# Attention and two expert mixtures on one core: VectorE takes low parts of the second expert, W2 pieces move to another queue, row stores wait

### What is the reference?

```python
# q, k, v: (2, 8, 768, 64); proj: (64, 6); x becomes (1536, 512)
attn = softmax(where(same_bucket(q, k, proj), q @ k.T / 8, -1e9)) @ v
x = attn.transpose(0, 2, 1, 3).reshape(1536, 512)

# mixture 0: 8 experts, w1 (8, 512, 1024), w2 (8, 1024, 512), top 2 of noisy logits
noisy = x @ w_gate + log1p(exp(x @ w_noise)) * noise
for e in range(8):
    for k in range(2):
        mask = top2[:, k] == e
        h = maximum(x[mask] @ w1[e], 0)
        out[mask] += top2_w[mask, k, None] * (h @ w2[e])

# mixture 1: the same with other weights, top 1, no noise
```

### What was edited?

In both mixtures VectorE writes low parts of expert 1 that GpSimd wrote: pieces 0 and 1 in mixture 0, pieces 0 to 3 in mixture 1. GpSimd's own pieces 4 and 5 of that expert come at row block 7 of the second sorting, pieces 6 and 7 after it. In mixture 0 VectorE writes the low parts of expert 0's W2 at other places: the first of them before the routing. SyncE loads the pieces 4 and 5 of expert 0, ahead of its store of the attention's rows; ScalarE no longer does, and rounds piece 4 before it does the exponentials of the routing. VectorE's second `find_rows` of mixture 0 comes after `xT_split(0)`, and TensorE sums with it (`sum_later(0, 1)`) between `turn_x(0)` and `up(0)`. `gate_weights` comes after the second tile's step. SyncE stores the mixed rows only when the last fetched rows have landed (`y_back[TT - 1]`).

```diff
@@ -440,6 +440,10 @@
                 sp.dma_start(x_d[m].rearrange("(t p) n -> p t n", p=P)[:, t:t + n],
                              x_sb[:, t // QT, t % QT:t % QT + n].rearrange("p t h d -> p t (h d)")).then_inc(x_st, 16)
 
+            for j in (4, 5):
+                sp.wait_ge(w_low, j - 1)
+                sp.dma_start(stage[:, j % STAGES, :].rearrange("p (c n) -> p c n", n=DM),
+                             piece(0, 0, j)).then_inc(stage_ld[j % STAGES], 16)
             sp.wait_ge(ys_zeroed, 16 * H)
             for b in range(B):
                 sp.wait_ge(s_o, S_O0 + (b + 1) * HB * 2)
@@ -451,6 +455,7 @@
             for m in range(2):
                 nt = NT[m]
                 if m == 1:
+                    sp.wait_ge(y_back[TT - 1], 16)
                     for t in range(TT):
                         sp.wait_ge(mixed, t + 1)
                         keep_x(1, t, 1)
@@ -575,8 +580,8 @@
                     if m == 1:
                         pool.wait_ge(mixed, t + 1)
                         if t == 7:
-                            pool.wait_ge(w_low, (E + 1) * GRAN)
-                            low_part(E + 1, 1, range(GRAN // 2))
+                            pool.wait_ge(w_low, (E + 1) * GRAN + GRAN // 2)
+                            low_part(E + 1, 1, range(GRAN // 2, GRAN - 2))
                     for j in range(TOPK[m]):
                         if t * TOPK[m] + j in fetch_at:
                             first_slot(m, fetch_at.index(t * TOPK[m] + j))
@@ -614,8 +619,8 @@
                     fetch_one(y_got(t) if m == 0 else rows_of(t), m, TOPK[m] - 1, t, y_back[t])
 
             sort_rows(0)
-            pool.wait_ge(w_low, GRAN)
-            low_part(1, 1)
+            pool.wait_ge(w_low, GRAN + 2)
+            low_part(1, 1, range(2, GRAN))
             with pool.Fori(2, E) as g:
                 low_part(g, g % 2)
             pool.wait_ge(rt_tab, 1)
@@ -624,7 +629,7 @@
             pool.wait_ge(w_low, E * GRAN + GRAN // 2)
             fetch_high(0)
             sort_rows(1)
-            low_part(E + 1, 1, range(GRAN // 2, GRAN))
+            low_part(E + 1, 1, range(GRAN - 2, GRAN))
             with pool.Fori(E + 2, 2 * E) as g:
                 low_part(g, g % 2)
             fetch_high(1)
@@ -752,9 +757,8 @@
             def table(m, e):
                 return act.value_load(tiles_upto[m][0:1, bass.ds(e, 1)], min_val=0, max_val=NT[m])
 
-            for j in (4, 5):
-                act.wait_ge(w_low, j - 1)
-                load_piece(0, 0, j)
+            act.wait_ge(s_qk, H * QT)
+            first_high(4)
             act.wait_ge(rt_sum, 2)
             nc.scalar.activation(soft[:], lg_sum[:, :, E:2 * E], ACT.Exp).then_inc(rt_z, 1)
             act.wait_ge(rt_z, 1)
@@ -763,8 +767,7 @@
             act.wait_ge(ys_zeroed, 16 * H)
             for j in (6, 7):
                 load_piece(0, 0, j)
-            act.wait_ge(s_qk, H * QT)
-            for j in range(GRAN // 2, GRAN):
+            for j in range(GRAN // 2 + 1, GRAN):
                 first_high(j)
             act.wait_ge(rt_d, 1)
             nc.scalar.activation(e1[:], e1[:], ACT.Exp).then_inc(rt_e1, 1)
@@ -948,6 +951,16 @@
             dve.wait_ge(s_o, S_O0 + H * 2)
             sum_heads(1)
 
+            def low_by_vector(m, e, j):
+
+                dve.wait_ge(w_high, (m * E + e) * GRAN + j + 1)
+                dve.wait_ge(w_low, (m * E + e) * GRAN + j)
+                at = e * SLOT + high_at(j)
+                vec.tensor_tensor(wring[:, at + DC * F:at + DC * F + GW], stage[:, j % STAGES, :],
+                                  wring[:, at:at + GW].bitcast(F32), ALU.subtract).then_inc(w_low, 1)
+
+            low_by_vector(0, 0, GRAN // 2)
+
             def bc(ap, shape, *axes):
                 for a in axes:
                     ap = ap.unsqueeze(a)
@@ -960,7 +973,7 @@
                     for t in range(TT):
                         mix_rows(t)
                     for j in range(GRAN // 2, GRAN):
-                        low_of_first(1, j)
+                        low_by_vector(1, 0, j)
                 if m == 0:
                     dve.wait_ge(consts_ld, 16 * LOADS)
                     dve.wait_ge(rt_sum, 2)
@@ -1018,10 +1031,6 @@
                 vec.engine_nop().then_inc(rt_pos, 1)
 
 
-                def find_rows(to, rows, n):
-                    vec.tensor_tensor(to, bc(rows, [P, n, P], 2), bc(count_up[:], [P, n, P], 1),
-                                      ALU.is_equal).then_inc(rt_hot, 1)
-
                 find_rows(row_hot[:, 0:TT], pos_f[:, 0], TT)
 
 
@@ -1041,8 +1050,11 @@
                     to = token_in[:, 0:kk * TT, i].rearrange("p (j t) x -> p j t x", t=TT)
                     vec.tensor_scalar(to[:, :, :, 0], b, part_no[:], None, ALU.mult)
                     link(vec.tensor_tensor(to[:, :, :, 1], b, bc(steps128[:], [P, kk, TT], 1), ALU.mult))
-                for j in range(kk):
-                    find_rows(row_hot[:, (1 - j) * TT:(2 - j) * TT], row_f[:, j], TT)
+                find_rows(row_hot[:, TT:2 * TT], row_f[:, 0], TT)
+
+            def find_rows(to, rows, n):
+                vec.tensor_tensor(to, bc(rows, [P, n, P], 2), bc(count_up[:], [P, n, P], 1),
+                                  ALU.is_equal).then_inc(rt_hot, 1)
 
             def later_rows(m):
 
@@ -1068,13 +1080,6 @@
                                               in1=cum[0:1, E - 1:E].broadcast_to([1, 3]), op0=ALU.add, op1=ALU.add))
                 vec.tensor_scalar(need[m][:], last_seen[0:1], cum[0:1, E - 2:E - 1], None, ALU.add).then_inc(rt_tab, 1)
 
-            def low_of_first(m, j):
-
-                dve.wait_ge(w_high, m * E * GRAN + j + 1)
-                at = high_at(j)
-                vec.tensor_tensor(wring[:, at + DC * F:at + DC * F + GW], stage[:, j % STAGES, :],
-                                  wring[:, at:at + GW].bitcast(F32), ALU.subtract).then_inc(w_low, 1)
-
             def gate_weights(m):
                 dve.wait_ge(rt_e1, m + 1)
                 if m == 0:
@@ -1158,23 +1163,31 @@
                     y_copy(t - 1)
                     hT_split(t)
 
+                if m == 1:
+                    low_by_vector(1, 1, 0)
+                    low_by_vector(1, 1, 1)
+                else:
+                    low_by_vector(0, 0, GRAN // 2 + 1)
                 xT_split(0)
+                if m == 0:
+                    find_rows(row_hot[:, 0:TT], row_f[:, 1], TT)
                 later_rows(m)
                 tables(m)
                 relu(0, 0)
                 if m == 0:
-                    low_of_first(0, GRAN // 2)
-                    low_of_first(0, GRAN // 2 + 1)
+                    low_by_vector(0, 0, GRAN // 2 + 2)
                 relu(0, 1)
                 xT_split(1)
                 hT_split(0)
                 if m == 0:
-                    low_of_first(0, GRAN // 2 + 2)
-                    low_of_first(0, GRAN // 2 + 3)
+                    low_by_vector(0, 0, GRAN // 2 + 3)
+                for j in ((0, 1), (2, 3))[m]:
+                    low_by_vector(m, 1, j)
+                step(1)
                 gate_weights(m)
                 dve.wait_ge(rt_tab, m + 1)
                 used = used_tiles(m)
-                with dve.Fori(1, NTMIN[m]) as t:
+                with dve.Fori(2, NTMIN[m]) as t:
                     step(t)
                 with dve.Fori(NTMIN[m], nt) as t:
                     with dve.If(used > t):
@@ -1342,21 +1355,25 @@
                 mm(pf_ps[:, w:2 * w], ones_b[:], ch, start=False, stop=True, skip_group_check=True).then_inc(rt_pf, 1)
                 keep_busy(10)
 
-                def sum_rows(out, hot, names, begin, end):
-                    for t in range(TT):
-                        ins = mm(out, hot[:, t], names[:, t], start=begin and t == 0, stop=end and t == TT - 1)
-                    return ins
-
                 hots = m * (1 + TOPK[0])
                 pe.wait_ge(rt_hot, hots + 1)
                 sum_rows(row_ps, row_hot[:, 0:TT], token, True, True).then_inc(rt_rows, 1)
                 keep_busy(8)
-                for j in range(TOPK[m]):
-                    pe.wait_ge(rt_hot, hots + 2 + j)
-                    ins = sum_rows(rows_ps, row_hot[:, (1 - j) * TT:(2 - j) * TT],
-                                   token_in[:, j * TT:(j + 1) * TT].rearrange("p t s x -> p t (s x)"),
-                                   j == 0, j == TOPK[m] - 1)
-                ins.then_inc(rt_rows, 1)
+                sum_later(m, 0)
+
+            def sum_rows(out, hot, names, begin, end):
+                for t in range(TT):
+                    ins = mm(out, hot[:, t], names[:, t], start=begin and t == 0, stop=end and t == TT - 1)
+                return ins
+
+            def sum_later(m, j):
+
+                pe.wait_ge(rt_hot, m * (1 + TOPK[0]) + 2 + j)
+                ins = sum_rows(rows_ps, row_hot[:, (1 - j) * TT:(2 - j) * TT],
+                               token_in[:, j * TT:(j + 1) * TT].rearrange("p t s x -> p t (s x)"),
```

(5 more changed lines are left out.)

### What does the profiler show before the change?

How to read it: one execution, slowest core, us unless ns; L and a number is a source line. 1 busy time by engine, 2 the same in 40 slices (tenths; PEclk the granted TensorE clock), 3 DMA queues, 4 the chain that set the end, 5 groups by cost and what they waited for, 6 DMA issues and landing times.

```text
span 951.0 us, 17154 instructions
## 1 busy us (share of the span) xinstructions
PE 860.3 (90%) x4678; PEld 735.9 (77%) x4679; DVE 580.5 (61%) x992; ACT 372.9 (39%) x625; POOL 407.0 (43%) x296
## 2 busy tenths in 40 slices
PE   3999999999994799999999999999778699999991
PEld 3898888889884677888888888888676578888871
DVE  4899999999985844444444444444476434444440
ACT  2778777787884014211111111210431343333003
POOL 2011010101122789633334252536318998795204
PEclk9999999999998798999999999999978989999996
DMA  6587669668785578543434252525755777685108
GB/s 151 120 243 225 151 192 271 187 153 242 228 308 190 196 256 266 199 132 123 142 97 168 80 174 85 179 68 179 251 212 177 252 241 244 213 262 157 44 33 276
DMA packets 101977, 175.12 MB, mean 184 GB/s; under 512 B 35712, under 2 KB 37760, under 8 KB 101952
## 3 DMA queue, kind: packets, MB, share of 16 engines
q1 hardware_dynamic: 66880, 82.79, 29.4%
q10 hardware_dynamic: 28672, 71.05, 22.9%
q0 software_dynamic: 6400, 20.98, 6.6%
HBM read 98.18 MB, written 57.15 MB: 163 GB/s over the span
## 4 chain that ended last, share of the span: by engine, by line
PE 76%; POOL 8%; DVE 6%; issue 4%; DMA 3%; ACT 2%; ACTq 0%; POOLq 0%; SPq 0%; DVEq 0%
PE bank L1434 8%; PE bank L1436 8%; PE bank L1435 8%; PE bank L1414 8%; PE bank L1416 7%; PE bank L1415 7%; PE bank L1239 7%; POOL wring L548 4%; POOL xs L583 3%; PE bank L1445 3%; PE bank L1250 3%; PE bank L1251 3%; PE bank L1227 3%; PE bank L1228 3%; PE bank L1266 2%
## 5 line engine op out<-in xcount | busy, mean ns | idle before, releaser
L548 POOL TENSOR_TENSOR wring<-stage,wring 128x1024 f32 (+1 forms) x120 | 283.4, 2399 | 171.0 <-ACT wring L749 164.8
L749 ACT ACTIVATE wring<-stage 128x1024 f32 (+1 forms) x116 | 121.1, 1059 | 374.2 <-POOL wring L548 145.8
L1414 PE MATMUL bank<-wring,xT_hl 128*128 (+1 forms) x352 | 145.2, 413 | 18.2 <-POOL wring L548 11.9
L1434 PE MATMUL bank<-wring,hT_hl 128*128 (+1 forms) x352 | 141.7, 402 | 3.0 <-DVE hT_hl L1145 3.0
L1416 PE MATMUL bank<-wring,xT_hl 128*128 (+1 forms) x352 | 141.0, 401 | 0.0
L1415 PE MATMUL bank<-wring,xT_hl 128*128 (+1 forms) x352 | 140.3, 399 | 0.0
L1152 DVE COPY work<-bank 128x512 f32<-128x512 f32 x44 | 30.5, 693 | 176.0 <-PE bank L1436 167.7
L1436 PE MATMUL bank<-wring,hT_hl 128*128 (+1 forms) x352 | 137.8, 391 | 0.0
L1435 PE MATMUL bank<-wring,hT_hl 128*128 (+1 forms) x352 | 137.2, 390 | 0.0
L1134 DVE TENSOR_SCALAR work<-bank 128x512 f32<-128x512 f32 x88 | 60.7, 691 | 111.3 <-PE bank L1416 108.9
L536 POOL TENSOR_TENSOR rinv<-rsum,least_sum 128x6 f32<-128x6 f32 x16 | 3.1, 195 | 227.3 <-ACT work L657 227.3
(11 more groups left out here) (181 smaller groups left out, 1383.0 us busy)
## 6 DMA issues: line engine op xcount, KB each, us to landing
stage<-in_moe_w_dram ACTq DMA_DIRECT2D x128, 512.0 KB, 3.9
wring<-wring SPq DMA_DIRECT2D x92, 192.0 KB
ys<-work SPq DMA_DIRECT2D x44, 256.0 KB, 3.7
work<-xs SPq DMA_DIRECT2D x38, 256.0 KB, 3.4
xs<-stage SPq DMA_DIRECT2D x8, 1024.0 KB, 5.1
ys<-stage SPq DMA_DIRECT2D x7, 1024.0 KB, 7.2
xs<-stage SPq DMA_DIRECT2D x7, 512.0 KB, 7.9
ys<-stage SPq DMA_DIRECT2D x7, 512.0 KB, 8.0
```

What stands on the lines that cost most here:

```text
L548: nc.gpsimd.tensor_tensor(wring[:, bass.ds(at + DC * F, GW)], stage[:, at_stage(g, j), :], wring[:, bass.ds(at, GW)].bitcast(F32), ALU.sub ...
L749: nc.scalar.activation(wring[:, bass.ds(parity * SLOT + high_at(j), GW)], stage[:, j % STAGES, :], ACT.Copy).then_inc(w_high, 1)
L1414: mm(o, xT_hl[:, 0, c, :], wh, start=c == 0, stop=False)
L1434: mm(y_ps[:], hT_hl[:, 0, c, :], wh, start=c == 0, stop=False)
```

### How long did it take before?

| | before |
|---|---|
| Time of the three runs | 950.89, 952.92, 954.06 us |
| The profiled execution's own time / span | 952.92 us / 951.0 us |
| TensorE busy | 860.3 us (90%) |
| VectorE, ScalarE, GpSimd busy | 580.5, 372.9, 407.0 us |
| TensorE busy from 330 to 395 us, granted clock | 61.14 us, 0.95 |
| TensorE busy from 358 to 364 us, granted clock | 5.54 us, 0.51 |
| TensorE busy from 667 to 700 us, granted clock | 26.89 us, 0.84 |
| TensorE busy from 688 to 694 us, granted clock | 5.63 us, 0.51 |
| TensorE busy from 730 to 770 us, granted clock | 31.98 us, 0.87 |
| TensorE busy from 395 to 667 us, granted clock | 272.00 us, 1.00 |

### Did it help?

Faster: a run takes 0.88% less time than it did.

The changed kernel took 942.11 us (median of 12 runs) where the kernel before took 949.59 us (median of 12). The ratio is 0.9912 with a 95% interval of 0.9889 to 0.9935, about 8.4 us faster. Four of the changed kernel's twelve executions took 958 to 965 us, none of the kernel before's did, and the ratio leaves them out; with them in, the means of the twelve are 948.2 and 949.7 us.

The account below looks back on a forecast made before the run. TensorE was taken to bound the kernel while tiles run, but to stop where an expert's low parts are late. Gains of 5.6 + 4 + 3 = 12.6 us take 952.9 to about 940.5 us, between 935 and 946.5.

Parts of the forecast that it names:

- the largest term of the prediction: First mixture, before expert 1: TensorE's 3.86 us wait and the slow clock behind it go, 6.5 us, less about 0.9 us.
- The slow clock behind that wait: First mixture, 358 to 364 us: 13 matmuls 0.43 us apart instead of 0.23 should speed up, 2.6 us gained.
- The moved row search: First mixture, second search for rows, moved between the first tile's transposes and its `up`: about 0.9 us lost.
- The second mixture: GpSimd has six parts to write instead of eight, ready at 757.3: 4 us gained, 4 us of TensorE's wait left.
- The stores behind the last fetches: Between the mixtures: the W2 piece and the fetched block land 3 to 4 us earlier, 3 us gained.
- The three terms' sum: First mixture 5.6 us net, second mixture 4 us, stores between the mixtures 3 us: 12.6 us gained in all.

### Why was the prediction right, and which terms were mis-sized?

**The main cause.** The gain comes first of all from the first mixture. There GpSimd had to write four low parts of 2.35 us each after its sorting before TensorE could start expert 1, and TensorE idled 3.4 to 3.9 us. VectorE writes two of them, at 1.23 us each, while GpSimd is still busy with the sorting's transfers, and TensorE no longer waits. With only these two parts given back to GpSimd the wait came back at 3.80 us, the kernel took 947.4 us where the changed one took 942.11, and the ratio to the kernel before rose from 0.9912 to 0.9993 (0.9971 to 1.0014). With only these two parts taken over in the kernel before (and the gate weights behind the second step), it was 2.9 us faster (ratio 0.9969, 0.9951 to 0.9988). This step had the largest term of the prediction, 6.5 us, of which 3.86 us were the wait, and its mechanism was right.

**The slow clock behind that wait was counted as certain, and it isn't.** The prediction added 2.6 us for thirteen matmuls at 0.43 us behind the wait. That was read from one trace, in which the granted clock from 358 to 364 us was 0.51. In a second trace of the same kernel, after a wait of 3.39 us, the clock was granted in full (1.00 from 357.5 to 364 us) and the matmuls came 0.23 us apart at once; in the kernel with the two parts given back, the slow stretch began 1.5 us late and was of eight or nine matmuls. So the term is 0 to 2.6 us, and not 2.6. The Trainium skill, "TensorE: Matmul & The Clock Gate", Part 1, says of a kernel's start that the count of slow matmuls differs from run to run of the same kernel. Behind this wait the two traces of the kernel before differ likewise, with thirteen and none. Behind the longer waits of the second mixture, 5.45 to 8.02 us, the slow clock came in all seven traces that were compared, for 1.4 to 2.4 us (24 `up` matmuls in 7.36 to 8.30 us, against 5.92 without it). By the second trace the stretch from the end of attention to VectorE's third copy of a result gains 3.9 us (74.2 to 70.3) and by the first 6.6 us, where the prediction had 5.6 us net.

**The moved row search.** VectorE's second search for rows in the first mixture now comes between the first tile's transposes and its `up`, and that was put at 0.9 us lost. From the end of attention to the first `up` matmul it is 22.4 us before (296.5 to 318.88) and 22.9 us after (295.8 to 318.69): 0.5 us lost. It was won back before expert 1: from the end of attention to the transposes for expert 1's first tile it is 57.1 us after, and 57.0 and 57.4 us in the two traces before. All of the rest together, without the three parts that gain, had a ratio of 1.0011 (0.9994 to 1.0027), so it is no hidden cost of several us.

**The second mixture was over-estimated.** VectorE takes over four parts there, which leaves GpSimd six after its sorting, where it had eight, before TensorE can start expert 2. The prediction had the six end 4 us earlier and TensorE's wait at 4 us. The wait went from 8.02 (7.46 in the second trace) to 5.60 us, and the stretch from the mixture's first result copy to its third from 35.2 (33.7) to 32.3 us: 1.4 to 2.9 us. By the first trace the end of the wait came 2.8 us sooner after the first `up` (43.3 and 40.5 us). GpSimd's parts took what the prediction reckoned (4.76 us for two before the last sorting transfers, 2.35 each after them), but its sorting ended 26.1 us after the first `up` (707.31 to 733.38), where it was 24.2 us before (718.19 to 742.36). The prediction had 0.8 us for that shift and it was 1.9 us, and this is the term that was mis-sized. Of the 1.1 us between them, 0.6 is in the prediction's own sum: from its start at 732.8 two parts (4.7 us) and the five last transfers (6.3 us, 736.08 to 742.36 in the first trace) end at 743.8, and not at 743.2. The other 0.4 is a later start: it was forecast 14.6 us after the first `up` and came at 15.05 (722.36). GpSimd had waited 6.60 us there for ScalarE's high part, which ended at 722.2, 0.3 us behind VectorE's fourth low part; ScalarE in turn had waited for VectorE's third, which ended at 720.6. With the wait at 5.60 us, the slow clock behind it stayed, as forecast, and it too differs by trace: the tile's 24 `up` matmuls took 8.30 and 7.36 us before and 7.87 us after. So from the second trace of before to the changed kernel's the wait is 1.9 us less and the slow clock costs 0.5 us more, which makes the 1.4 us. With the four parts given back to GpSimd the kernel was 3.0 us slower by its ratio (0.9944, 0.9927 to 0.9961, which overlaps the changed kernel's interval).

**The stores behind the last fetches.** Between the mixtures the rows' stores no longer run beside the fetches that VectorE waits for. That was predicted at 3 us, and the mechanism was right. VectorE's wait for a fetched block was 7.71 us with the stores at once again, 4.95 us with them held back, and the stretch from the first mixture's last result copy to the second's first was 64.1 and 61.5 to 61.7 us. That makes 2.5 us; the timed runs have 2.0 us, which is inside their uncertainty. The stores landed in time: the first slot's rows were fetched at 701.12 us, 0.8 us after VectorE's last instruction for them (700.21 and 0.15), and its transposes began 3.5 us later, as they did before (712.03 to 715.48).

**Where the sum ended.** The three terms' sum, 12.6 us, was predicted and 8.4 us measured (6.2 to 10.5 by the interval), inside the range of 935 to 946.5 us. From the second trace of the kernel before to that of the changed kernel it is 7.2 us: 3.9 in the first mixture, 2.2 between the mixtures, 1.4 in the second, 0.5 in its later tiles, and 0.8 lost at the end. From the first trace it would be 14.0 us, and 6.6, 2.9 and 2.9 in the same stretches. The prediction read all its prices off the first trace, an execution of 952.92 us where the median was 949.59; that is the step to correct. That the forecast of 940.5 us comes within 1.6 us of the measured 942.11 is in part luck: the gain was put 4.2 us too high, and it was taken off a time 3.3 us too high.

**What stays open.** The timed parts don't add up well. Undone one at a time they cost 7.7, 3.0 and 2.0 us, 12.7 in all, where the three undone together cost 9.4 us (ratio 1.0011 for 0.9912) and the whole change gives 8.4. The first mixture's part costs 7.7 us to undo, and gives 2.9 us when it is put alone into the kernel before. By the intervals the one is uncertain by 3.0 us and the other by 1.8, so the 4.8 us between them are more than the 3.5 us that both allow together: the parts may really depend on one another, but no trace shows how.

### What carries over to other kernels?

When one engine is late with a chain of small jobs that several engines could do, give some of them to an engine that is idle at that very time: two parts of 1.23 us were enough to end the wait here. Price the wait itself, and give the slow clock behind a wait as short as this one (3.4 to 3.9 us) only a part of its price, since it came in one execution and not in the next; a second trace of the same kernel shows which terms are steady. And transfers that nobody waits for yet are worth holding back behind those that somebody does: twelve 256 KB stores cost 2.5 us in another's wait. Last, keep a chain of small VectorE instructions well away from GpSimd's arithmetic: the next section has a trace in which such a chain, moved too near, held TensorE up for 18 us.

### What did the runs show of the hardware?

A tiny VectorE instruction can be held for microseconds by GpSimd's work. The timeline of the changed kernel, VectorE's gate weights in the second mixture and GpSimd at that time, and then the same in the first trace of the kernel before:

```profile
732.49 0.24 DVE L1100 TENSOR_REDUCE raw<-raw 128x12 f32<-128x96 f32 x1
732.77 5.41 DVE L1101 TENSOR_SCALAR raw<-raw 128x12 f32<-128x12 f32 x1
...
733.38 32.87 POOL L553 TENSOR_TENSOR wring<-stage,wring 128x1024 fp32r<-128x1024 f32 x14
```

```profile
730.70 5.42 DVE L1096 TENSOR_SCALAR raw<-raw 128x12 f32<-128x12 f32 x1
...
726.65 9.43 POOL L548 TENSOR_TENSOR wring<-stage,wring 128x1024 fp32r<-128x1024 f32 x4
```

In the changed kernel the instruction on 128x12 elements took 5.41 us, and GpSimd had begun its parts of 2.35 us at 733.38; it ended at 738.18, where the second part did (733.38 plus 4.7). In the first trace of the kernel before the instruction of the same kind took 5.42 us, from 730.70 to 736.12, and GpSimd's four parts ended at 736.08. In the first mixture, with no GpSimd arithmetic at the time, the same kind of instruction took 0.17 us. VectorE's copies out of the matmul banks took their usual 0.69 us beside GpSimd's parts (two at 347.84, 1.29 us together, when GpSimd began at 348.07). The Trainium skill, "SBUF — State Buffer", in the section "SBUF: two separate sides", says that GpSimd and some kinds of VectorE instruction share a pair of ports as an exclusive lock, that whichever starts first has it for a whole instruction, and that the other fully blocks. The traces agree that VectorE blocks, but it was held over more than one of GpSimd's instructions: at 730.70 the part then running ended at about 731.4 and VectorE got its turn 4.7 us later. Nor did the first to start win: by the record VectorE began at 732.77 and GpSimd's part 0.6 us after it. TensorE ran on without a gap meanwhile in both traces. In the changed kernel the first mixture's gate weights end at 346.83 and GpSimd's parts begin at 348.07, a margin of 1.2 us; in the kernel before they were done at 336, 12 us ahead.

There the hold cost nothing. It can cost much, as the trace of the changed kernel with the second mixture's parts given back shows, of an execution of 966.43 us. VectorE, GpSimd and TensorE in the first mixture:

```profile
348.21 14.72 DVE L1093 TENSOR_TENSOR raw<-raw 128x12 f32<-128x12 f32 x1
362.96 2.27 DVE L1094 TENSOR_TENSOR raw<-raw 128x12 f32<-128x12 f32 x1
...
348.91 23.20 POOL L553 TENSOR_TENSOR wring<-stage,wring 128x1024 fp32r<-128x1024 f32 x10
...
374.10 1.97 PE L1459 MATMUL bank<-ident,work 128*128 128x128 f32 x8 [18.34 <-DVE work L1139]
```

The gate weights began 2.7 us later than in the changed kernel's trace (346.76 for 344.07) and ran into GpSimd's parts. One instruction was held over six parts and four more over one each, VectorE's next work from the matmul banks came behind them, and TensorE waited 18.34 us. The trace with all three parts undone has the same: 19.14 us for the one instruction, and TensorE waited 22.77 us. None of the changed kernel's own executions of 958 to 965 us was traced, so that this is what made them long is likely and not shown.
